# An attention loop feeding a router: the order of three small products and of the placing step

## The edit

On TensorE, the transpose of the pick of tile t - 2 moves from behind the route to a place in front of `keys_values`, and the route of tile t - 3 moves from in front of `within` to behind it. On VectorE, `place` (of t - 3) and `choose` (of t - 1) swap places. All instructions, shapes and waits stay.

```diff
@@ VectorE, loop over the tiles
                 if t < KEPT:
                     add_state(t)
+                if t >= 1:
+                    choose(t - 1)
                 if 3 <= t < TILES - LATE + 3:
                     place(t - 3)
-                if t >= 1:
-                    choose(t - 1)
                 if t >= 2:
                     run_experts(t - 2)
@@ TensorE, loop over the tiles
                 if t >= B:
                     between(t)
+                if t >= 2:
+                    transpose_pick(t - 2)
                 if t < KEPT:
                     keys_values(t)
+                within(t)
                 if t >= 3:
                     route(t - 3)
-                if t >= 2:
-                    transpose_pick(t - 2)
-                within(t)
```

## The program it belongs to

```python
# attention, by blocks: out = (q k^T * decay) v + (q * lam^i) kv_state
kv_state = lam_block * kv_state + (k * rev_pow)^T v
# mixture of experts: pick one expert for each token, in order of the sequence
fresh_e = argmax(logits[b, s])
e = fresh_e if s == 0 or local_gate[b, s] < 0.5 else prev_e
out[b, s] = p[e] * (relu(x[b, s] @ w1[e]) @ w2[e])
# then: sigmoid(conv(x)) * (x @ w_val) @ w_out
```

## The kernel as it stood

| what | value |
|---|---|
| time, median of 3 runs | 346.91 us (346.90 to 347.42) |
| span of the profiled execution | 345.0 us |
| TensorE busy (PE) / weight load (PEld) | 337.2 us (98%) / 304.9 us (88%) |
| VectorE busy (DVE) | 236.2 us (68%) |
| ScalarE (ACT) / GpSimd (POOL) busy | 177.2 us (51%) / 68.9 us (20%) |
| chain that ended last | PE 85%, DVE 8%, ACT 2%, DMA 2%, issue 2% |
| 45 to 50 us: busy PE / DVE / POOL | 5.00 / 4.54 / 4.80 us |
| 70 to 75 us: busy PE / DVE / POOL | 3.40 / 4.52 / 2.55 us |

### Its profile

How to read it: one execution, slowest core, us unless ns; L and a number is a source line. 1 busy time by engine, 2 the same in 40 slices (tenths; PEclk the granted TensorE clock), 3 DMA queues, 4 the chain that set the end, 5 groups by cost and what they waited for, 6 DMA issues and landing times.

```text
span 345.0 us, 6786 instructions
## 1 busy us (share of the span) xinstructions
PE 337.2 (98%) x2558; PEld 304.9 (88%) x2558; DVE 236.2 (68%) x513; ACT 177.2 (51%) x300; POOL 68.9 (20%) x66
## 2 busy tenths in 40 slices
PE   8999999979999999999999999999999999999996
PEld 7888888869989889899899898998999898889986
DVE  5779999986974826818629357277183799999910
ACT  2334555514734635628346357274473887577422
POOL 3634899944000000000000000000220650000000
DMA  7999999343894593693764936937321450100112
GB/s 192 417 410 405 403 404 399 139 170 124 279 339 175 161 345 121 262 330 124 252 234 125 349 138 235 345 113 259 108 63 48 139 155 30 61 32 30 65 61 91
DMA packets 31148, 70.15 MB, mean 203 GB/s; under 512 B 2704, under 2 KB 3216, under 8 KB 30608
## 3 DMA queue, kind: packets, MB, share of 16 engines
q1 hardware_dynamic: 26192, 59.25, 47.4%
q0 software_dynamic: 1920, 6.29, 5.5%
q10 hardware_dynamic: 3008, 4.22, 3.3%
HBM read 55.08 MB, written 14.68 MB: 202 GB/s over the span
## 4 chain that ended last, share of the span: by engine, by line
PE 85%; DVE 8%; ACT 2%; DMA 2%; issue 2%; POOL 0%; SPq 0%; DVEq 0%; ACTq 0%; POOLq 0%
PE bank L1274 81%; DMA qkv_sb<-qkv 2%; DVE w_raw L1205 2%; PE bank L1431 2%; ACT w_raw L771 1%; DVE scores_sb L914 1%; DVE w_sp L1169 1%; DVE bank L961 1%; DVE member_rank L959 1%; ACT w_raw L773 1%; PE bank L1344 1%; DVE w_raw L1220 0%; DVE hold L958 0%; PE bank L1477 0%; DVE x_all L1177 0%
## 5 line engine op out<-in xcount | busy, mean ns | idle before, releaser
L1274 PE MATMUL bank<-w_sp,h_sp 128*128 128x512 f32 (+1 forms) x480 | 106.8, 381 | 0.1
L1274 PEld LDWEIGHTS bank<-w_sp,h_sp 128*128 128x128 f32 x480 | 86.4, 188 | 16.8 <-DVE w_raw L1220 0.3
L1274 PE MATMUL bank<-x_sp,w_sp 128*128 128x256 f32 x768 | 93.6, 283 | 0.0
L1274 PEld LDWEIGHTS bank<-x_sp,w_sp 128*128 128x128 f32 x768 | 93.1, 192 | 0.5
L1004 DVE TENSOR_TENSOR w_sp<-w_raw,w_sp 128x1024 fp32r<-128x1024 f32 x63 | 74.4, 1221 | 11.8 <-ACT w_sp L631 11.5
L631 ACT ACTIVATE w_sp<-w_raw 128x1024 fp32r<-128x1024 f32 x68 | 68.5, 1056 | 13.6 <-PE bank L1274 13.6
L1084 DVE SCALAR_TENSOR_TENSOR h_sp<-bank,h_sp 128x512 fp32r<-128x512 f32 x32 | 22.0, 689 | 57.4 <-ACT h_sp L670 57.4
L670 ACT ACTIVATE h_sp<-bank 128x512 fp32r<-128x512 f32 x32 | 19.1, 598 | 46.5 <-PE bank L1274 46.5
L574 POOL DMA_INDIRECT x_all<-y_slots,early_u x3 | 3.8, 1277 | 165.2 <-DMA y_slots<-y_out 164.6
L1274 PE MATMUL bank<-w_sp 128*128 128x384 f32 x192 | 35.5, 338 | 0.5 <-ACT w_sp L757 0.5
L1274 PEld LDWEIGHTS bank<-w_sp 128*128 128x128 f32 x192 | 33.5, 188 | 2.0 <-DVE w_sp L1169 0.8
(11 more groups left out here) (147 smaller groups left out, 381.5 us busy)
## 6 DMA issues: line engine op xcount, KB each, us to landing
w_raw<-w SPq DMA_DIRECT2D x32, 1024.0 KB, 5.7
qkv_sb<-qkv SPq DMA_DIRECT2D x22, 512.0 KB, 12.4
x_slots<-zeros SPq DMA_DIRECT2D x4, 1024.0 KB, 15.0
x_in<-x_slots SPq DMA_DIRECT2D x7, 512.0 KB, 6.8
y_slots<-y_out ACTq DMA_DIRECT2D x7, 512.0 KB, 5.5
out<-x_in SPq DMA_DIRECT2D x11, 256.0 KB, 2.0
w_raw<-w_val SPq DMA_DIRECT2D x1, 1024.0 KB, 5.2
w_raw<-w_out SPq DMA_DIRECT2D x1, 1024.0 KB, 6.3
```

The lines of the kernel that those rows point to most:

```text
L1274: return nc.tensor.matmul(o, lhsT, rhs, start=start, stop=stop, skip_group_check=free)
```

## Measured

The edit cost 0.53% of the run time.

The changed kernel takes 349.30 us (median; 347.85 to 350.44) against 347.19 us of before in the same series: a ratio of 1.0053, with a 95% interval of 1.0028 to 1.0077. In a second series of its own it was 1.0033 (1.0012 to 1.0054). It is slower, by 0.3 to 0.5 per cent.

A forecast was written before the change was run, and what follows sets the result against it. TensorE was taken to bound the loop up to tile 9, until 56.58 us, then VectorE the last tiles. The terms 0.22 + 0.27, about 0.5 us, some perhaps hidden, gave 347.3 us, range 346.6 to 348.1.

The forecast's parts named there:

- two things fall on this path: On the TensorE-then-VectorE chain: tile 9's state released 0.22 us later, and placing in tile 10 waiting about 0.27 us.
- The second term: VectorE in tile 10: choosing would end at 62.90, the route at 63.17, so placing waits about 0.27 us.
- The later state of tile 9: Tile 9's keys and values come behind one transpose more, so its state, and VectorE's chain, come 0.22 us later.
- The case for faster: TensorE's transpose, keys and values and products within run with smaller gaps, saving about 0.13 us in nine tiles: 346.2; faster 0.10.

## Afterwards

### Why the prediction was wrong

**The main cause of the outcome** is that the new order makes two things later: GpSimd gets the slots for its scatter late all through the loop, and VectorE gets through the last tiles more slowly. At full clock the changed kernel took 1.04 us more than before in one series (0.71 in another; 0.49 among the executions at a clock of 0.994 or 0.995). At full clock, with GpSimd's scatter put behind its split of weights the excess was 0.50, with the old order in the last two tiles 0.58, and with both 0.06. The two are thus of about equal size, but only roughly, as each number is the median of a few executions. The rest of the 2.11 us by which the median rose, from 347.19 to 349.30, is the clock: four of the seven executions ran with TensorE below its full clock. The kernel before does this too, in 32 of 69 executions; whether the change makes it more frequent (12 of 19) stays open.

**The step that failed: "two things fall on this path".** The forecast summed a later state (0.22 us) and a wait for the route (0.27 us) on the path of TensorE and VectorE, and put GpSimd at nothing without a reason, although the table of busy times had it at 4.80 of 5 us in the middle of the loop. Placing hands GpSimd the slots for its scatter. Placed behind choosing, tile 3's slots came late, the scatter waited 1.11 us, and the train of scatter, split and scaled keys behind it had no slack: TensorE stood 0.70 us for the keys of tile 9. Choosing first alone, with TensorE untouched, cost 0.87 us; that is more than half of the excess, so the parts of the change do not simply add. How the late slots reach the end is not settled. With the split put first, TensorE still waited 0.45 us in front of tile 9, VectorE's chain to tile 10 came only 0.11 us earlier, and the trace shows no more of the 0.5 us won. A late landing of the early gather, which fetches the first expert's rows, cost 0.50 us in one trace of the changed kernel and nothing in another; in three kernels the profiled execution with a late gather was 0.5 to 0.9 us above its kernel's median at full clock. Whether the change makes that more frequent is open too.

**The second term: placing waits for its route in tile 10.** The forecast had 0.27 us for it. From the masking of tile 10 to that of tile 11 the kernel took 0.36 us longer (5.12 instead of 4.76), and the old order in the last two tiles brought 4.76 back, though the trace of that kernel shows no gain at the last ranks (65.50 us beside 65.54). With choosing first alone, where the route is early and placing does not wait, the stretch took 4.89. So the wait itself is worth about 0.23, close to the forecast (the route ended at 63.54 and placing began at 63.58), and the other 0.13 is the new order of VectorE's own steps, which the forecast took as free. Another 0.14 us came between there and the ranks of tile 10: one step of VectorE lasted 0.82 us instead of 0.69, for a reason that is not shown.

**The later state of tile 9** was forecast at 0.22 us. Counted from the first product of keys and values, the state started 46.73 us in instead of 46.58, 0.15 later; but that is what is left of TensorE's gain in the tiles and its wait for GpSimd, not the transpose alone.

**The case for faster came true within a tile and was worth nothing.** It was held unlikely that products which follow each other in the new order would close gaps. The route now issues 0.01 us ahead of the scores (46.81 and 46.82), where it had cost about 0.20 in its old place, and tiles took 5.13 and 5.34 us in turn instead of 5.31, counted from state to state. VectorE's masks then held every second tile (TensorE waited 0.20 us for one at 40.66), as the forecast expected. Even with the early split and the old order in the last two tiles the kernel stayed at 346.77 beside 346.71, with GpSimd waiting 1.11 us for the load of tile 9.

**The range** ended at 348.1. At full clock the changed kernel comes out near that end (347.81 to 348.81), but by luck: the forecast had no term for GpSimd. The measured median of 349.30 holds over 1 us more, since four of seven executions ran below full clock, of which the forecast knew nothing.

### What to carry to other kernels

When a step moves back on one engine, list every engine that waits for its result, the slow ones in front: an engine that is busy 4.8 of 5 us, as GpSimd was here, has little slack to take up a wait of 1.1 us, and TensorE stood for its next product. Where order is changed in a loop, look at its last iterations by themselves, where fewer products stand between a wait and what releases it. And a gain on the engine that seems to bound a loop is worth only what the other engines leave of it: here VectorE's masks and GpSimd's scaled keys left nothing.

### What the runs showed of the hardware

TensorE's granted clock can fall in the pause between the loop and the experts. The changed kernel in its second series, windows of 2 us (busy time and count of PE, PEld, DVE, ACT, POOL; then granted clock, DMA share, GB/s):

```profile
72.00:74.00 2.00, 0.67 (x6) 0.41 (x4) 1.83 (x6) 0.11 (x1) 1.33 (x2) 1.00 0.77 261
74.00:76.00 2.00, 1.16 (x7) 0.89 (x6) 1.80 (x6) 0.00 (x0) 0.00 (x0) 1.00 0.13 48
76.00:78.00 2.00, 2.00 (x10) 1.98 (x11) 1.57 (x11) 0.00 (x0) 0.00 (x0) 0.52 0.00 0
78.00:80.00 2.00, 2.00 (x13) 1.98 (x12) 0.00 (x0) 0.25 (x1) 1.05 (x2) 0.63 0.00 0
80.00:82.00 2.00, 2.00 (x16) 1.81 (x15) 1.58 (x4) 0.84 (x2) 1.70 (x2) 1.00 0.62 238
```

After 4 us in which TensorE was busy for 1.83, the granted clock was 0.52 and 0.63 for two windows, mostly the lower of its two levels (1.2 GHz). From the last ranks to the first product of the experts it then took 5.00 us, against 3.49 in the first trace of this kernel, which kept its clock: 1.5 us, within the 0.9 to 1.6 us by which executions at about 0.995 are longer. The trace of before has a pause like it (busy 1.08 and 1.16 of 2 us) and kept 1.00, yet in 32 of 69 timed executions that kernel was below full clock: one and the same schedule can go either way. The Trainium skill (TensorE: Matmul & The Clock Gate, What's actually happening) says that the clock falls to half when TensorE has been idle and returns with activity. The trace agrees on the two levels and on the return, with its 0.52 behind the pause and 1.00 again at 80 us; but here TensorE was not idle in the pause, only busy for less than half of it.

The landing of one gather of 512 KB (two transfers of 256 KB), issued at nearly the same place in each kernel, took from 2.9 to 4.8 us without a cause that these runs show. The views of its two transfers in the changed kernel in its first trace, and in its second:

```profile
DMA to landing us min/median/max: 4.7/4.8/5.0
```

```profile
DMA to landing us min/median/max: 2.7/2.9/3.0
```
